# Top-k search of an attention tile on VectorE: the whole row, or the maximum and minimum of its two halves

## The edit

VectorE itself takes the elementwise maximum and minimum of the two half-rows of tile 2 (`rest_upper`, `rest_lower`, 288 columns each) at the start of a round. Tile 2 is then searched as tiles 0 and 1 are: seven steps on `rest_upper`, three on `rest_lower`. The padding of tile 2's second list with a very small number goes away, as it now gets 16 true entries. GpSimd's `fold` for tiles 0 and 1 stays.

```diff
--- before.py
+++ after.py
@@ -65,7 +65,7 @@
 LATE_SUMS = 2
 DIFFERENCES = (1, 1, 0, 0, 1, 1, 2, 2)
 TOP_BUFS = 3
-CHAIN_STEPS = CHAIN * GROUP + SMALL_CHAIN * FOLDED
+CHAIN_STEPS = (CHAIN + SMALL_CHAIN) * GROUP
 
 TOKENS = BATCH * SEQ
 D = HEADS * HEAD
@@ -505,7 +505,8 @@
             fall = hb("fall", [P, FOLDED, HALF])
             upper = hb("upper", [P, FOLD_BUFS, FOLDED, HALF])
             lower = hb("lower", [P, FOLD_BUFS, FOLDED, HALF])
-            work = hb("work", [P, SEQ])
+            rest_upper = hb("rest_upper", [P, HALF])
+            rest_lower = hb("rest_lower", [P, HALF])
             top = hb("top", [P, TOP_BUFS, GROUP, TOP_STEP * TOPK])
             smaller = hb("smaller", [P, GROUP, TOPK // 2 + 1])
             kth = hb("kth", [P, TOP_BUFS, GROUP])
@@ -573,6 +574,7 @@
         fold_step = sem("fold_step")
         top_pads_ready = sem("top_pads_ready")
         rest_pads_ready = sem("rest_pads_ready")
+        rest_step = sem("rest_step")
         pair_step = sem("pair_step")
         kth_ready = sem("kth_ready")
         shift_ready = sem("shift_ready")
@@ -752,7 +754,6 @@
         def _(pool):
             nc.gpsimd.memset(q_rest[:, :, :], 0.0).then_inc(rest_pads_ready, 1)
             nc.gpsimd.memset(top[:, :, :, 1:2], HUGE).then_inc(top_pads_ready, 1)
-            nc.gpsimd.memset(top[:, :, FOLDED:GROUP, 3:TOPK + 2:TOP_STEP], -HUGE).then_inc(top_pads_ready, 1)
             nc.gpsimd.memset(sums[:, :, :, 1:2], EPS).then_inc(sum_pads_ready, 1)
 
             def key_differences(r):
@@ -1174,33 +1175,31 @@
                     steps[0] += 1
                     return steps[0]
 
-                def full(k, before):
-                    if k == 0:
-
-                        wait_apart(dve, passed, scores_copied, scored(r, FOLDED))
-                    return select(k, scores[:, r % RING, FOLDED, :] if k < 2 else work[:, :], work[:, :],
-                                  best_eight(r, FOLDED, k // 2), before)
-
-                upper_at, lower_at, full_at = [0] * FOLDED, [0] * FOLDED, 0
-                if r == 0:
-                    for k in range(CHAIN):
-                        full_at = full(k, full_at)
-                for k in range(CHAIN):
-                    if k < 2:
-
-                        wait_apart(dve, passed, fold_step, r * 3 + (1 if k == 0 else 3))
-                    for i in range(FOLDED):
-                        part = upper[:, slot, i, :]
+                halves = [scores[:, r % RING, FOLDED, n * HALF:(n + 1) * HALF] for n in range(2)]
+                wait_apart(dve, passed, scores_copied, scored(r, FOLDED))
+                for part, larger in ((rest_upper, ALU.max), (rest_lower, ALU.min)):
+                    nc.vector.tensor_tensor(part[:, :], halves[0], halves[1], larger).then_inc(rest_step, 1)
+
+                orders = ((FOLDED,), range(FOLDED)) if r == 0 else (range(GROUP),)
+                upper_at, lower_at = [0] * GROUP, [0] * GROUP
+                for order, k in itertools.product(orders, range(CHAIN)):
+                    for i in order:
+                        if k < 2 and i == 0:
+
+                            wait_apart(dve, passed, fold_step, r * 3 + (1 if k == 0 else 3))
+                        if k == 0 and i == FOLDED:
+                            wait_apart(dve, passed, rest_step, r * 2 + 1)
+                        part = upper[:, slot, i, :] if i < FOLDED else rest_upper[:, :]
                         upper_at[i] = select(k, part, part, best_eight(r, i, k // 2), upper_at[i])
                         if k == INVERSE_AT + 1 and i == 0 and r > LATE_SUMS:
                             inverses(r - 1)
-                    if r > 0:
-                        full_at = full(k, full_at)
-                    if k == 0:
-
-                        wait_apart(dve, passed, fold_step, r * 3 + 2)
-                    for i in range(FOLDED if k < SMALL_CHAIN else 0):
-                        part = lower[:, slot, i, :]
+                    for i in order if k < SMALL_CHAIN else ():
+                        if k == 0 and i == 0:
+
+                            wait_apart(dve, passed, fold_step, r * 3 + 2)
+                        if k == 0 and i == FOLDED:
+                            wait_apart(dve, passed, rest_step, r * 2 + 2)
+                        part = lower[:, slot, i, :] if i < FOLDED else rest_lower[:, :]
                         lower_at[i] = select(k, part, part, best_eight_lower(r, i, k // 2), lower_at[i])
                     if k == INVERSE_AT and r > LATE_SUMS:
                         full_sums(r - 1)
@@ -1215,7 +1214,7 @@
                     full_sums(r - 1)
                     inverses(r - 1)
 
-            dve.wait_ge(top_pads_ready, 2)
+            dve.wait_ge(top_pads_ready, 1)
             dve.wait_ge(sum_pads_ready, 1)
             for r in range(ROUNDS):
                 one_round(r)
```

## What the kernel has to compute

```python
def _attn_ref(q, k, v) -> np.ndarray:       # q, k, v: (4, 8, 576, 64)
    B, H, S, D = q.shape
    top_k = 32
    scale = 1.0 / np.sqrt(D)
    scores = scale * np.matmul(q, k.transpose(0, 1, 3, 2))
    kth = np.partition(scores, -top_k, axis=-1)[..., -top_k:-top_k + 1]
    mask = scores >= kth
    scores = np.where(mask, scores, -1000000000.0)
    scores = scores - np.max(scores, axis=-1, keepdims=True)
    attn = np.exp(scores)
    attn = attn / (np.sum(attn, axis=-1, keepdims=True) + 1e-09)
    return np.matmul(attn, v).astype(np.float32)

def _moe_ref(x, w1, w2, w3, w_out) -> np.ndarray:      # 2304 tokens, 512 -> 768 -> 512
    h = np.maximum(np.maximum(x @ w1, x @ w2), x @ w3)
    return (h @ w_out).astype(np.float32)

# then _moe2_ref: a gate picks one of 8 experts (512 -> 1024 -> 512) for each token
```

## Where the time went without the edit

| | |
|---|---|
| median of 3 runs | 941.12 us (941.03 to 941.14) |
| the profiled execution's own time | 940.93 us |
| its span in the trace | 939.3 us |
| busy, TensorE (matmul) | 893.5 us, 95% |
| busy, VectorE | 719.3 us, 77% |
| busy, GpSimd | 618.3 us, 66% |
| busy, ScalarE | 566.0 us, 60% |

### Profiler output for the unedited kernel

How to read it: one execution, slowest core, us unless ns; L and a number is a source line. 1 busy time by engine, 2 the same in 40 slices (tenths; PEclk the granted TensorE clock), 3 DMA queues, 4 the chain that set the end, 5 groups by cost and what they waited for, 6 DMA issues and landing times.

```text
span 939.3 us, 17673 instructions
## 1 busy us (share of the span) xinstructions
PE 893.5 (95%) x5132; PEld 690.4 (74%) x5133; DVE 719.3 (77%) x2191; ACT 566.0 (60%) x1274; POOL 618.3 (66%) x592
## 2 busy tenths in 40 slices
PE   5698989999999999999999999999999999999997
PEld 2354958668685777759686786858686898998996
DVE  6999999999999999999999999999803721251211
ACT  3776778678777787778786787766532321332221
POOL 7989888877877798868888778774552421231221
PEclk9799999999999999999999999999999999999999
DMA  8612112321212212121211221111052161116110
GB/s 268 209 46 60 48 47 68 97 83 46 70 47 58 67 49 69 44 72 57 58 57 46 82 59 56 48 37 37 16 157 93 46 225 42 48 36 233 45 56 33
DMA packets 69270, 70.84 MB, mean 75 GB/s; under 512 B 15456, under 2 KB 50560, under 8 KB 69184
## 3 DMA queue, kind: packets, MB, share of 16 engines
q1 hardware_dynamic: 65264, 59.44, 20.9%
q0 software_dynamic: 3920, 10.40, 3.5%
HBM read 59.05 MB, written 10.76 MB: 74 GB/s over the span
## 4 chain that ended last, share of the span: by engine, by line
PE 82%; issue 6%; DVE 5%; ACT 4%; POOL 3%; DMA 0%; SPq 0%; DVEq 0%; POOLq 0%; ACTq 0%
PE m_ps L1443 19%; PE m_ps L1525 11%; PE m_ps L1469 9%; PE o_ps L1416 8%; PE s_ps L1508 8%; PE t_ps L1400 6%; PE m_ps L1457 6%; PE s_ps L1383 4%; PE o_ps L1508 3%; PE s_ps L1378 3%; DVE top L1171 2%; PE t_ps L1378 2%; PE m_ps L1476 2%; PE m_ps L1462 1%; PE t_ps L1497 1%
## 5 line engine op out<-in xcount | busy, mean ns | idle before, releaser
L823 POOL TENSOR_TENSOR scores<-scores,below 128x576 f32<-128x576 f32 x144 | 182.6, 1283 | 90.0 <-ACT below L961 89.6
L1443 PE MATMUL m_ps<-xT,w_sb 128*128 128x192 f32 x1152 | 200.6, 328 | 1.6 <-ACT xT L1003 1.6
L1443 PEld LDWEIGHTS m_ps<-xT,w_sb 128*128 128x128 f32 x1152 | 185.5, 190 | 5.6 <-issue 3.6
L1171 DVE MAX8 top<-upper 128x8 f32<-128x288 f32 x384 | 159.3, 448 | 0.3 <-issue 0.3
L996 ACT COPY probsT<-t_ps 128x384 f32<-128x384 f32 x240 | 106.6, 492 | 38.3 <-PE t_ps L1400 38.3
L1173 DVE MATCH_REPLACE8 upper<-top,upper 128x288 f32<-128x288 f32 x288 | 125.4, 443 | 0.2 <-issue 0.2
L831 POOL TENSOR_SCALAR probs<-probs,inverse 128x576 f32<-128x576 f32 x144 | 105.1, 748 | 30.9 <-DVE inverse L1161 30.7
L1400 PEld LDWEIGHTS t_ps<-ident,probs 128*128 128x128 f32 x720 | 86.1, 141 | 44.8 <-issue 20.7
L1400 PE MATMUL t_ps<-ident,probs 128*128 128x128 f32 x720 | 103.6, 275 | 13.0 <-ACT probsT L996 11.8
L969 ACT ACTIVATE probs<-scores,shift 128x576 f32<-128x576 f32 x144 | 111.9, 784 | 2.3 <-POOL scores L823 1.8
L961 ACT ACTIVATE below<-scores,steep_kth 128x576 bf16<-128x576 f32 x144 | 109.4, 777 | 2.2
(11 more groups left out here) (208 smaller groups left out, 1749.9 us busy)
## 6 DMA issues: line engine op xcount, KB each, us to landing
k_sb<-keys_t SPq DMA_DIRECT2D x48, 288.0 KB, 2.6
v_sb<-values SPq DMA_DIRECT2D x48, 256.0 KB, 2.7
raw<-e_w SPq DMA_DIRECT2D x12, 1024.0 KB, 5.3
maxout_rows<-x_rows SPq DMA_DIRECT2D x18, 256.0 KB, 2.2
q_sb<-queries_t SPq DMA_DIRECT2D x48, 64.0 KB, 2.5
w_sb<-w SPq DMA_DIRECT2D x2, 1536.0 KB, 8.5
q_rest<-queries_t SPq DMA_DIRECT2D x96, 16.0 KB, 2.3
v_sb<-values SPq DMA_DIRECT2D x48, 32.0 KB, 2.6
```

The lines of the kernel that those rows point to most:

```text
L823: nc.gpsimd.tensor_tensor(scores[:, r % RING, i, :], scores[:, r % RING, i, :], below[:, i, :], ALU.subtract).then_inc(masked_ready, 1)
L1171: nc.vector.max(best, src).then_inc(topk_step, 1)
L1443: ins = nc.tensor.matmul(dst[:, a * BLK:(a + 1) * BLK], w_sb[:, w, c, (first + a) * P:(first + a + 1) * P], xT[:, m % 2, c, b % SPAN * BLK ...
```

## On the chip

The edit hardly moved the run time (+0.27%).

| | before | after |
|---|---|---|
| median | 941.03 us (940.88 to 941.14, 11 runs) | 943.68 us (942.12 to 944.15, 11 runs) |
| span in the trace | 939.3 us | 942.2 us |
| busy, VectorE | 719.3 us | 724.4 us |
| busy, GpSimd | 618.3 us | 639.7 us |

The ratio after to before is 1.0027, with a 95% interval of 1.0018 to 1.0036: slower by 2.65 us. Forecast were 945.5 us (937.5 to 956), slower with a chance of 0.63.

A forecast was written before the change was run, and what follows sets the result against it. VectorE and TensorE were taken to pace attention together, VectorE alone the first four rounds. To the 941.03 us before came +3 us over 42 rounds and +1.5 us at the start: 945.5 us, 8 in 10 between 937.5 and 956.

The forecast's parts named there:

- the sign: Whole kernel: slower with a chance of 0.63, faster 0.25, within 0.2% 0.12.
- What bounds the kernel: Attention: VectorE and TensorE pace together, each under half a microsecond spare per round; VectorE alone sets the first four rounds.
- What goes and what comes: VectorE per round: 4.8 us of searches replaced by 3.9 us plus two 0.4 us TENSOR_TENSOR, saving 0.1 to 0.2 us.
- That the pair is disturbed: Just after kth, the two TENSOR_TENSOR wait beside GpSimd's division or fold: 1.2 us for the pair, +0.3 us per round.
- The cost in the later rounds: 42 rounds after the start-up: spare time absorbs about half of VectorE's +0.3 us; 0.05 to 0.1 us each, +3 us.
- The cost in the start-up: First four rounds, set by VectorE alone beside a nearly full GpSimd: +1.5 us.

## Looking back

### Why the prediction had the sign right and two of its terms wrong

The change made the kernel slower by 2.65 us (943.68 us against 941.03 us) because two VectorE instructions with two inputs in SBUF wait for GpSimd's running instruction in the first rounds, when VectorE sets the pace. With each of the two instructions made to read one input (it copies a half-row where the changed kernel compares two), everything else kept, the kernel took 939.36 us: 4.3 us less than the changed kernel and 1.7 us less than the one before. The first is the price of the collisions, the second what the shorter searches are worth without them.

- *What bounds the kernel.* The prediction said that VectorE and TensorE pace attention together, with VectorE alone setting the first four rounds. The traces bear out the order but not the length: VectorE's lead lasts into rounds 8 and 9: with the halves taken only from round 8 on, these two rounds still made TensorE 0.4 us later. TensorE in the changed kernel is 2.72 us late where it resumes the maxout products after the search of round 7 (135.04 us, and 132.32 us before), and 2.69 us late after the last search (666.74 and 664.05 us). With one-input instructions it is early by 1.57 us at the first place and by 1.62 us at the second. Once TensorE sets the pace it repeats its pattern of rounds at the delay that it inherited.

- *What goes and what comes.* Forecast was a saving of 0.1 to 0.2 us per round without disturbance. With one-input instructions a round took 13.12 us against 13.35 us, so 0.23 us; the pair was estimated at 0.8 us and took 0.73 us. Right, a little too small.

- *That the pair is disturbed.* The hint was a single row, a two-input instruction of 120 columns that took 1.35 us beside GpSimd at the end of the search. It was right: 288 columns took up to 2.07 us beside a GpSimd instruction of 1.80 us, and 0.45 us with one input beside the same instruction. The Trainium skill (SBUF — State Buffer, Who interferes with whom) says that a VectorE instruction with two SBUF inputs contends with a GpSimd instruction that reads SBUF, and that a `tensor_reduce` never does on this chip; the trace agrees, by 2.07 us against 0.45 us.

- *The cost in the later rounds* is the term that failed most. The prediction had the pair hold VectorE for 1.2 us in each round, so 0.3 us more per round, had spare time absorb about half, and charged 3 us in all over 42 rounds. (Half of 0.3 us is 0.15 us; the sum used 0.05 to 0.1 us without a reason for it.) Measured, the pair held VectorE for 1.06 us in the mean of rounds 8 to 47: for 0.9 us in 19 of them, which then took 13.28 us, less than before, and for 0.75 to 1.97 us in the others, beside divisions as well as beside folds. That is 0.1 us more per round than before and not 0.3 us, and spare time took all of it and not half: TensorE's delay did not grow after the first rounds, and VectorE's waits for the exponentials, 8.8 us from 88 to 660 us before, shrank to 5.9 us. With the whole row searched in rounds 0 to 7 and the halves in the other 40, the kernel took 941.86 us, 0.85 us above before with an interval that holds no change. TensorE was 0.49 us late in its trace, made by the pairs of rounds 8 and 9 while VectorE still led; another 0.4 us lay outside the traced span, and no run shows why.

- *The cost in the start-up* was too small: forecast 1.5 us, and the search of round 7 ended 2.80 us late. The stretch was taken as four rounds and each was priced by an average, but collisions are uneven. Round 1 lost 1.99 us, since its pair met GpSimd's difference of the weights, which is 1.80 us long and was not looked at; rounds 2 and 3 gained 0.2 us each, as the pair fell into a gap just ahead of the divisions (0.46 and 0.45 us); round 4 lost 0.95 us. With halves in the first eight rounds only, the kernel took 942.83 us, 1.8 us above before.

The forecast of 945.5 us was 1.8 us too high. It took the larger part of the loss from the wrong stretch, and two errors of opposite sign, 3 us too many later and 1.3 us too few at first, partly cancelled. The sign and the cause rest on the mechanism; that the number came so near is in part luck.

One point stays open. The changed kernel's executions spread over 2.0 us (942.12 to 944.15 us), those of the kernel with one-input instructions over 0.4 us. That small shifts decide anew each time which collisions happen would explain it, and a kernel that searched the whole row in round 1 alone, and so undid only that round's collision, shows such a shift: its next pair, 2 us earlier, met the end of a fold and made that round 1.28 us longer, and the kernel took 942.86 us. But no two executions of the same kernel were traced, so this is argued and not shown.

### What to carry to other kernels

Before work is added to VectorE, look at its form as well as its length: a two-input instruction on SBUF operands beside a busy GpSimd can cost the rest of GpSimd's running instruction, so price it by GpSimd's timeline at that very moment, row by row, and by its longest instruction in the stretch that sets the pace. The effect is told apart cheaply by swapping in a one-input instruction of the same length, for the time alone. In this kernel a delay made before the main engine set the pace was kept to the end, and one made later, on an engine with slack, was absorbed; so sum such costs by stretch and not over all rounds alike.

### What the runs showed of the hardware that was not expected

Who pays in a collision depends on what GpSimd runs. Beside its two-input differences, VectorE's pair took turns with them: the first ended 0.3 us after GpSimd's first, the second 0.3 us after its next (2.07 and 1.04 us, against 0.47 and 0.45 us undisturbed). Beside three one-input divisions VectorE in most rounds waited at most once and then ran both instructions in a row, and GpSimd's three went from 2.19 to 2.67 us. Below the pair holds VectorE for 0.89 us:

```profile
119.65 0.60 DVE L1181 TENSOR_TENSOR rest_upper<-scores 128x288 f32<-128x288 f32 x1
120.17 0.45 DVE L1181 TENSOR_TENSOR rest_lower<-scores 128x288 f32<-128x288 f32 x1
```
```profile
118.47 2.67 POOL L832 TENSOR_SCALAR probs<-probs,inverse 128x576 f32<-128x576 f32 x3 [0.80 <-DVE inverse L1162]
```

The Trainium skill (SBUF — State Buffer, Who interferes with whom) puts it down to the order of issue which of the two blocks. The trace of round 8 above fits for the first instruction; that the second passes a division already due is shown here by the 0.45 us alone. It is no rule: in two rounds that met the same divisions one of them did come between the two instructions, at 554.68 us (0.46 and 0.92 us) and in round 4:

```profile
65.20 0.72 DVE L1181 TENSOR_TENSOR rest_upper<-scores 128x288 f32<-128x288 f32 x1 [0.28 <-issue]
65.84 1.00 DVE L1181 TENSOR_TENSOR rest_lower<-scores 128x288 f32<-128x288 f32 x1
```
```profile
64.10 2.44 POOL L832 TENSOR_SCALAR probs<-probs,inverse 128x576 f32<-128x576 f32 x3
```

No run here shows what decides between the two orders.
